# Layer 2 of a two-MLP kernel: pairs of chunks in two phases, the second product also by seven products for eight

## The edit

For each pair there are now two phases. Phase 1 does the seven products of all eight steps one after another, and every tile of the nonlinear step of both chunks is kept on chip (`g_early`, `g_late`, in the freed half of `w_hi`/`w_lo`'s second-weight columns). Phase 2 does the second product of both chunks as seven products of half size too: the (2 chunks x 2 tiles) of g against combinations of `w_out2`, which are made once in the first chunk of layer 2 and stored in DRAM as `w_out2_ops`. In phase 2 the stationary operand is a 128x128 piece of g or of a sum of g tiles, made into high and low parts in a ring of three buffers, and the moving operand is a weight combination of 256 columns. Before, 1,536 matmuls moving 512 columns did the second products of the four pairs; now 2,688 moving 256 columns do. In phase 1 the number of matmuls and their size are as before; three of the seven results now accumulate in PSUM on top of an earlier one, once that has been copied out.

```diff
+    ORDER1 = [1, 2, 6, 4, 7, 5]
+    ORDER2 = [1, 4, 2, 6, 5, 7, 3]
+    RING = 3
+    wo = nc.dram_tensor("w_out2_ops", [NPROD, P, NP, BANK], F32, kind="Internal").ap()
...
 @@ TensorE
-            pair_step(At(NC), NF - 2, At(0), At(0), 0)
+            for f in range(NF - 2, NF):
+                output(At(NC), f, 2)
...
+            def block_product(p, k, sp):
+                n = LOADS * p + NP + k
+                half, turn = load_place(n)
+                name = ORDER2[k]
+                at = used2(p, k, sp) - 1
...
+                pe.wait_ge(ring_ready, at + 1)
+                fresh = name not in (6, 7)
+                for e in range(2):
+                    s = 2 * sp + e
+                    weights = piece(8 * half + s)
+                    w_high, w_low = weights[:, 0:DM // 2], weights[:, DM // 2:]
+                    for m in range(MT):
+                        into = out_banks[name][:, m // 2, m % 2 * (DM // 2):(m % 2 + 1) * (DM // 2)]
+                        hi, lo = [ring[:, at % RING, l, e, m * P:(m + 1) * P] for l in range(2)]
+                        for i, (lhs, rhs) in enumerate(((hi, w_high), (hi, w_low), (lo, w_high))):
+                            mm = nc.tensor.matmul(into, lhs, rhs, start=(fresh and s == 0 and m % 2 == 0 and i == 0),
+                                                  stop=(s == NP - 1 and i == 2), skip_group_check=True)
+                mm.then_inc(ring_used, 1)
+
+            def pair(p):
                 for s in range(NP):
+                    product(p, s, 1)
+                    if s:
+                        product(p, s - 1, 3)
+                    for name in ORDER1[1:]:
+                        product(p, s, name)
+                for k in range(NPROD):
+                    for sp in range(HALF_NP):
+                        block_product(p, k, sp)
+                        if k == 0 and sp == 0:
+                            product(p, NP - 1, 3)
...
 @@ ScalarE
+            def ring_high(p, k, sp):
...
+                nc.scalar.copy(ring[:, at % RING, 0], g_pair(q, sp)).then_inc(ring_hi, 1)
...
 @@ VectorE
+            def ring_low(p, k, sp):
+                at = used2(p, k, sp) - 1
+                q = {1: (0, 0), 4: (1, 1), 2: (0, 1), 6: (1, 1), 5: (0, 0), 7: (1, 0), 3: (0, 1)}[ORDER2[k]]
+                dve.wait_ge(ring_hi, at + 1)
+                nc.vector.tensor_tensor(ring[:, at % RING, 1], g_pair(q, sp), ring[:, at % RING, 0].bitcast(F32),
+                                        ALU.subtract).then_inc(ring_ready, 1)
...
+            def pair(p, more):
+                g = NP * p + NP - 1
+                for s in range(NP):
+                    pair_hidden(p, s)
+                    if p == 0 and s == 0:
+                        take_out(At(NC))
+                h22(p, NP - 1)
+                for sp in range(2):
+                    ring_low(p, 0, sp)
+                bend(g, 1, g_tile(NF - 1, 0))
+                h12(p, NP - 1)
+                bend(g, 2, g_tile(NF - 1, 1))
+                bend(g, 3, g_tile(NF - 2, 1))
+                s3(p, HALF_NP - 1)
+                for k in range(NPROD):
+                    for sp in range(HALF_NP):
+                        if k or sp >= 2:
+                            ring_low(p, k, sp)
+                        if k == 1:
+                            s2(p, sp)
+                        if k == 2:
+                            s1(p, sp)
+                        if k == 3:
+                            s4(p, sp)
+                        if sp == 2 and k == 3:
+                            block_sum(p, 2, p1_o, p1_out, ALU.add, c11_done)
...
+                        if more:
+                            for step, o in {(4, 0): [(diff, T1), (diff, T3)], (4, 1): [(op_low, B11)], (4, 2): [(op_low, B21)],
+                                            (4, 3): [(diff, T2)], (5, 0): [(diff, T4)], (5, 1): [(op_low, T1)],
+                                            (5, 2): [(op_low, B22)], (5, 3): [(op_low, T3)], (6, 0): [(op_low, T2)],
+                                            (6, 1): [(op_low, T4)]}.get((k, sp), []):
+                                step(False, p + 1, o)
+                block_sum(p, 6, u2_o, u4_out, ALU.add, c12_done)
...
 @@ SyncE, beside the first chunk of layer 2
-            load_raw(True, At(0))
+            load_raw(True, 0)
             store_y(At(NC - 1))
-            sp.wait_ge(h_ready, NC * NF)
-            load_wp(0)
-            sp.wait_ge(h_ready, (NC + 1) * NF)
-            load_wp(1)
+            for m in range(MT):
+                sp.wait_ge(y_stored[m], DMA * NC)
+            load_wo(0)
+            load_wo(1)
+            for n in range(NP):
+                if n == NP - 1:
+                    sp.wait_ge(h_ready, (NC + 1) * NF)
+                    load_ops1(0, 0)
+                store_wo(n)
+                if n + 2 < NP:
+                    load_wo(n + 2)
+            for half in range(2):
+                sp.wait_ge(wo_stored[half], DMA * NP)
+            load_ops1(0, 1)
```

More of the change, by code:

```diff
@@ L82, in attention_two_mlps @@
     NPAIR = (NC - 1) // 2
[L83 to L93, removed]
+    B11, B21, T1, B22, T3, T2, T4 = range(7)
+    NPROD = 7
+    PIECE = {1: 0, 2: 1, 4: 2, 5: 3, 6: 4, 7: 5, 3: 6}
+    INPUT = {1: B11, 2: B21, 3: B22, 4: T4, 5: T1, 6: T2, 7: T3}
+    ROLE = {1: 0, 6: 0, 7: 0, 2: 1, 4: 2, 5: 3, 3: 3}
+    ORDER1 = [1, 2, 6, 4, 7, 5]
+    ORDER2 = [1, 4, 2, 6, 5, 7, 3]
+    OPERAND2 = {1: 0, 2: 1, 3: 2, 5: 3, 6: 4, 7: 5, 4: 6}
+    LOADS = NP + NPROD
+    HALF_NP = NP // 2
+    RING = 3
     KV_ORDER = [(0, 0), (0, 1), (1, 0), (0, 2), (1, 1), (0, 3), (1, 2), (1, 3)]
@@ L135, in attention_two_mlps @@
             pass
-        with nc.sbuf_tensor("g_late", [P, NF - 1, CHUNK], F32) as g_late:
+        with nc.sbuf_tensor("raw_first", [P, 10, CHUNK], F32) as raw_first:
+            pass
+        with (nc.sbuf_tensor("ring", [P, RING, 2, 2, CHUNK], F32R) as ring,
+              nc.sbuf_tensor("u3_t", [P, CHUNK], F32) as u3_t):
             pass
@@ L168, in first_tail, with raw_tiles, x_tile, g_tile @@
             return xo_hl[:, 1, :, hp * (S - CHUNK):(hp + 1) * (S - CHUNK)]
[L170 to L176, removed]
+        bank_set = [[ps_a[:, 0, :], ps_a[:, 1, :], ps_h[:, 0, :], ps_h[:, 1, :]], [ps_y[:, m, :] for m in range(MT)]]
+        out_banks = {1: ps_a[:], 6: ps_a[:], 7: ps_a[:], 4: ps_h[:], 2: ps_y[:, 0:2], 3: ps_y[:, 0:2], 5: ps_y[:, 2:4]}
+        p1_t, u2_t = sq_f[:, 0, :], sq_f[:, 1, :]
+        p1_o, p4_o, u2_o, p5_o = [stage[:, i, :].rearrange("p (b t) -> p b t", b=2) for i in range(4)]
+        def raw_tiles(first):
+            if first:
+                return [raw_first[:, 2 * i:2 * i + 2, :] for i in range(5)]
+            return [act_f[:], sq_f[:], raw_right[:, 0:2, :], raw_right[:, 2:4, :], g_early[:, NF - 2:NF, 0:DM]]
+        def x_tile(first, o):
+            r11, r21, r12, r22, t1 = raw_tiles(first)
+            return {B11: r11, B21: r21, T1: t1, B22: r22, T3: r12, T2: r11, T4: r21}[o]
+        def g_tile(f, side):
+            return (g_early, g_late)[side][:, f, DM:2 * DM]
+        def g_pair(q, sp):
+            i, j = q
+            f = 4 * sp + j
+            return (g_early, g_late)[i][:, f:f + 3:2, DM:2 * DM]
         def piece(n):
@@ L182, in pieces, with load_place, slot1, done1 @@
             return xc[:].rearrange("p a l k t -> p (a l k t)")[:, n * BANK:(n + count) * BANK]
[L184 to L196, removed]
+        wo_hl = pieces(0, NPROD).rearrange("p (o l c) -> p o l c", o=NPROD, l=2)
+        def load_place(n):
+            return (n + 1) % 2, n // 2
+        def slot1(n, name):
+            half, turn = load_place(n)
+            return 8 * half + (PIECE[name] if PIECE[name] < 6 else 6 + turn % 2)
+        def done1(p, s, name):
+            at = 8 * NPROD * p
+            if name == 3:
+                return at + (NPROD * (s + 1) + 1 if s + 1 < NP else NPROD * NP)
+            if s == 0:
+                return at + ORDER1.index(name) + 1
+            return at + NPROD * s - 1 + ([1, 3] + ORDER1[1:]).index(name) + 1
+        def used2(p, k, sp):
+            return 4 * NPROD * p + 4 * k + sp + 1
         def q_unit(s):
@@ L240, in attention_two_mlps @@
         wq_stored = [sem(f"wq_stored{i}") for i in range(2)]
+        wo_loaded = [sem(f"wo_loaded{i}") for i in range(2)]
+        wo_sum_done = sem("wo_sum_done")
+        wo_hi_done = sem("wo_hi_done")
+        wo_ready = sem("wo_ready")
+        wo_stored = [sem(f"wo_stored{i}") for i in range(2)]
         raw_loaded = sem("raw_loaded")
@@ new lines, in load_ops2 @@
+            def load_ops2(p, k):
+                n = LOADS * p + NP + k
+                half, turn = load_place(n)
+                for part in range(2):
+                    if k < 2:
+                        sp.wait_ge(product_done, done1(p, NP - 2 + k, 3 if part else 5))
+                    else:
+                        sp.wait_ge(ring_used, used2(p, k - 2, 2 * part + 1))
```

(124 more changed lines are left out.)

401 lines of the change are left out of this document (253 added, 148 removed).

## The program it belongs to

```python
def reference(**kwargs):                      # q, k, v: (8, 8, 576, 64)
    attn_out = _attn_ref(**attn_kwargs)       # attention against keys and values pooled by 8
    x = attn_out.transpose(0, 2, 1, 3).reshape(4608, 512)
    x = _moe_ref(x=x, **moe_kwargs)           # layer 1: relu(x @ w_in)**2 @ w_out, d_ff 2048
    return _moe2_ref(x=x, **moe2_kwargs)      # layer 2

def _moe2_ref(x, w_in, w_out):                # (4608,512) (512,2048) (2048,512)
    h = x @ w_in
    g = np.where(h >= 1, h, np.where(h <= -1, 0.0, (h + 1) ** 2 / 4.0))
    return (g @ w_out).astype(np.float32)
```

## The kernel as it stood

| | before |
|---|---|
| device time, median of 3 | 1713.44 us (1713.36 to 1716.36) |
| profiled execution, its span | 1712.7 us |
| PE (TensorE matmul) busy | 1700.2 us, 99%, 8182 matmuls |
| PEld (weight load) busy | 1373.7 us, 80% |
| DVE (VectorE) busy | 870.7 us, 51% |
| ACT (ScalarE) busy | 689.3 us, 40% |
| POOL (GpSimd) busy | 229.2 us, 13% |
| chain that ended last | PE 96%, DVE 2%, DMA 1%, issue 1% |
| granted TensorE clock | full speed in all 40 slices |

### One profiled run, no edit

One profiled execution on the slowest core, in us unless ns is written; L12 is line 12 of the kernel. 1 busy time (PEld: TensorE's weight loads), 2 busy tenths in 40 slices (PEclk: granted clock), 3 DMA queues, 4 the chain that ended last, 5 costly groups with the idle time before them and its releaser, 6 DMA issues.

```text
span 1712.7 us, 21979 instructions
## 1 busy us (share of the span) xinstructions
PE 1700.2 (99%) x8182; PEld 1373.7 (80%) x8182; DVE 870.7 (51%) x1415; ACT 689.3 (40%) x1213; POOL 229.2 (13%) x255
## 2 busy tenths in 40 slices
PE   9999999999999999999999999999999999999999
PEld 7777777777777777777888788888888888888887
DVE  6664434434344343443544556556555755566552
ACT  5443333333333333333433434444344434444441
POOL 5333313223132231320000000000000000000000
PEclk9999999999999999999999999999999999999999
DMA  6544232233232332324654501333333233233310
GB/s 172 140 137 127 84 97 78 65 100 87 76 97 66 100 87 73 99 67 155 234 210 140 191 1 68 145 117 114 111 129 129 82 146 113 107 113 111 129 68 25
DMA packets 119651, 188.06 MB, mean 110 GB/s; under 512 B 40704, under 2 KB 77056, under 8 KB 114432
## 3 DMA queue, kind: packets, MB, share of 16 engines
q1 hardware_dynamic: 119552, 186.68, 33.5%
HBM read 135.27 MB, written 51.38 MB: 109 GB/s over the span
## 4 chain that ended last, share of the span: by engine, by line
PE 96%; DVE 2%; DMA 1%; issue 1%; ACT 0%; SPq 0%; POOL 0%; ACTq 0%; POOLq 0%
PE ps_y L1289 45%; PE ps_h L1247 25%; PE ps_a L1314 9%; PE ps_h L1314 9%; PE ps_a L1197 2%; PE ps_a L1221 2%; PE ps_a L1234 2%; PE ps_a L1211 1%; DMA wq_raw<-in_moe_w_in 0%; DVE sq_f L930 0%; PE ps_y L1129 0%; DMA xc<-attn_out_hl 0%; ACT act_f L700 0%; PE ps_a L1146 0%; DVE probs L870 0%
## 5 line engine op out<-in xcount | busy, mean ns | idle before, releaser
L1247 PE MATMUL ps_h<-xc,w_hi 128*128 128x512 f32 x1264 | 399.4, 397 | 0.4 <-DMA xc<-attn_out_hl 0.4
L1289 PE MATMUL ps_y<-w_hi,g_hl 128*128 128x512 f32 x1152 | 388.8, 389 | 1.5 <-ACT stage L720 1.5
L1289 PE MATMUL ps_y<-g_hl,w_hi 128*128 128x512 f32 x1152 | 365.6, 398 | 1.7 <-DVE g_hl L934 1.7
L930 DVE TENSOR_TENSOR sq_f<-act_f 128x512 f32<-128x512 f32 x144 | 108.4, 753 | 392.3 <-ACT act_f L700 392.3
L1247 PEld LDWEIGHTS ps_h<-xc,w_hi 128*128 128x128 f32 x1264 | 230.6, 188 | 53.8 <-issue 9.2
L1289 PEld LDWEIGHTS ps_y<-g_hl,w_hi 128*128 128x128 f32 x1152 | 209.5, 188 | 57.2 <-issue 16.7
L1289 PEld LDWEIGHTS ps_y<-w_hi,g_hl 128*128 128x128 f32 x1152 | 216.2, 188 | 46.8 <-DVE w_lo L859 1.9
L1247 PE MATMUL ps_h<-xc,w_lo 128*128 128x512 f32 x632 | 247.3, 391 | 0.0
L1289 PE MATMUL ps_y<-g_hl,w_lo 128*128 128x512 f32 x576 | 225.3, 391 | 0.0
L1289 PE MATMUL ps_y<-w_lo,g_hl 128*128 128x512 f32 x576 | 224.1, 389 | 0.0
L700 ACT ACTIVATE act_f<-ps_h 128x512 f32<-128x512 f32 x144 | 86.0, 597 | 336.5 <-PE ps_h L1247 335.7
(11 more groups left out here) (146 smaller groups left out, 1873.6 us busy)
## 6 DMA issues: line engine op xcount, KB each, us to landing
xc<-w_in_ops SPq DMA_DIRECT2D x32, 1792.0 KB, 7.3
xc<-attn_out_hl SPq DMA_DIRECT2D x32, 512.0 KB, 4.0
attn_out_hl<-xo_hl SPq DMA_DIRECT2D x56, 288.0 KB, 2.2
out<-stage SPq DMA_DIRECT2D x36, 256.0 KB, 3.5
stage<-in_moe_w_in SPq DMA_DIRECT2D x32, 256.0 KB, 3.6
stage<-in_moe_w_out SPq DMA_DIRECT2D x32, 256.0 KB, 4.5
mlp_out_hl<-stage SPq DMA_DIRECT2D x32, 256.0 KB, 2.5
w_in_ops<-wq_hl SPq DMA_DIRECT2D x8, 1024.0 KB, 5.7
```

The lines of the kernel that those rows point to most:

```text
L930: nc.vector.tensor_tensor(sq_f[:, f % 2, :], act_f[:, f % 2, :], act_f[:, f % 2, :], ALU.mult).then_inc(square_done, 1)
L1247: mm = nc.tensor.matmul(ps_h[:, f % 2, :], left[:, f, kd * P:(kd + 1) * P], xc[:, buf, right, kd, :], start=(kd == 0 and n == 0), stop=(kd ...
L1289: mm = nc.tensor.matmul(ps_y[:, m, :], left, right, start=(f == 0 and n == 0), stop=(f == NF - 1 and n == 2))
```

## On the chip

The edit cost 1.2% of the run time.

The kernel after takes 1733.0 us (1731.6 to 1736.8, 4 runs), the kernel before in the same comparison 1713.8 us: ratio 1.0115, 95% interval 1.0101 to 1.0129. The change costs about 19 us. Its profiled execution has a span of 1730.8 us, 18.1 us over the one of before.

The account below looks back on a forecast made before the run. TensorE was taken to bound the pairs, running matmuls without a gap at full clock. Sum: 1713.4 - 24 (matmuls) + 20 (opening gaps) + 4 (VectorE) + 8 (late weights, extra splits) = 1721 us, range 1700 to 1780.

Parts of the forecast that it names:

- The matmuls save 24 us: In the pairs, 1,536 matmuls of 226.2 ns (347 us) go and 2,688 of 120 ns (323 us) come: 24 us less.
- The fear that weight loads with a record of 188 ns could not follow that fast: In phase 2, nothing before loaded 128 columns every 120 ns (record 188 ns); called the worse tail, near 1795 us.
- Two waits at the opening of phase 2: TensorE waits about 2.2 us for the first ring buffer, 2.7 us for the third: 5 us a pair, 20 us.
- VectorE nearly full in the middle of phase 2: In the fourth to sixth product, with a ring of three, it costs perhaps 1 us a pair, 4 us.
- The lead-in, 8 us: First step's weights asked for late, plus extra splits in the first chunk: an estimated 8 us.
- the late weights: First step's weights are asked for 5.4 us of matmuls before use and land in 7.3 us or more.
- gaps half as long: If ScalarE and VectorE run ahead of TensorE, the gaps halve and the time ends near 1703 us.
- 150 ns a matmul: If weight loading slows the new 256-column matmuls to 150 ns each, the time would be near 1795 us.

## Review

### Why the forecast was right in direction and too small

The forecast was 1721 us, 8 us slower; the measured time is 1733 us, 19 us slower. **The two-phase form does save its matmuls, about 29 us, and loses 47 us again to gaps of TensorE and to the half clock that follows them: 27 us at the openings of the second phase, 20 us where the first chunk of layer 2 also makes the weight combinations and hands over to the pairs.** Two steps of the forecast failed: it priced a gap at its length and had no term for the clock behind it (12 us), and it sized the lead-in at 8 us, which measured 20 with its share of that clock. With the openings alone mended (the ring filled during phase 1) the same kernel took 1703.9 us, with the early load of the combinations' first input as well 1696.9 us, against 1713.8 us before.

- *The matmuls save 24 us (120 ns for each of 256 columns, as 226 ns for 512 is 213 plus 13).* Right in kind, and 5 us too small: 29 us. From start to start the matmuls of 512 columns took 226.7 ns, those of 256 columns 117.3 to 120.0 ns. The 13 ns on top are the most that was seen for 256 columns: at half clock, starts 427 and 213 ns apart put the bare columns at 213 and 107 ns of the full clock, so 256 columns had 11 to 13 ns on top. With no wait at the openings all had 117.3 ns, which would have saved 33 us. The fear that weight loads with a record of 188 ns could not follow that fast was empty.
- *Two waits at the opening of phase 2, 2.2 and 2.7 us, 20 us in four pairs.* Right: 2.2 and 2.8 us between starts beyond the usual spacing, 18.4 us of idle time in eight waits. The forecast found them by following VectorE's program order with durations of the kernel before.
- *VectorE nearly full in the middle of phase 2, 4 us.* It cost nothing. VectorE was busy for 35 of 40 us and no matmul waited for it. That three ring buffers even out the order of its work is a likely reason; fewer buffers were not tried.
- *The lead-in, 8 us.* Right in kind and less than half of the size: the first chunk took 14.8 us more, the second step waited another 3.3 us, and the half clock behind that cost 1.6 us. The forecast had the late weights (1.8 and 3.3 us between starts). It had no term for ScalarE standing at a split for a load of 512 KB that began only after the four stores of the last chunk, ahead of the nonlinear step on which TensorE depends (4.8 us between starts). It had none either for the last tile, whose nonlinear step now has only the matmuls of one tile to hide behind (2.1 us), nor for delays of 0.2 to 0.5 us at four tiles between. Putting the splits behind that step gained nothing (1733.2 us), since the wait moved to the weights; starting the load earlier gained 5 us.
- *The missing term: the clock.* The forecast priced a gap at its length. The trace before had the full clock everywhere, and a program that hardly let TensorE idle cannot show what an idle time of 2 us costs. In the kernel after, eight gaps are followed by 3.4 us each at 1.2 GHz, in which TensorE loses 1.5 to 1.6 us: some 7.5 us at the openings and 4.8 us in the lead-in, 12 of the 19 us. With useless matmuls in the waits the clock stayed full there and the pairs took 650 to 651 us instead of 657; with eight pauses of 2.1 us in the kernel before, three were followed by half clock, and the time rose by 24 us for 17 us of idle time.

The terms as measured: -29 (matmuls) + 20 (gaps at the openings) + 7.5 (half clock there) + 0 (VectorE) + 20 (lead-in, with its half clock) = 18.5 us, and the two profiled runs differ by 18.1. The forecast made the matmuls and VectorE 9 us too dear and the lead-in and the clock 20 us too cheap, so part of its nearness is luck. Two of its other cases do not follow from its own terms: gaps half as long take 10 us from 1721 and make 1711, not 1703, and 150 ns a matmul add 81 us and make about 1802, not 1795.

What stays open: why one gap of 2.1 us halves the clock and the next of the same length does not; what sets the spacing of 117.3, 118.7 or 120.0 ns that phase 2 keeps behind its opening (3.7 us in the kernel after); and how much of a median the filling of the gaps really gains (2.4 to 3.0 us in the times, 5.5 to 6.4 us in the traces).

### What to carry to other kernels

When a change cuts a dense stream of matmuls into phases, follow VectorE's and ScalarE's program order across each boundary: the first operand of the new phase should be made during the old one, at a place in that order where nothing on TensorE's path stands behind it. Price each idle time of TensorE of 2 us or more at its length plus the half clock that may follow (here 1.5 to 1.6 us more), even if the trace before shows the full clock throughout. And work put "beside" a stage brings its own chain of load, split and store, which ends in the buffers of the next stage: mending one wait on such a chain moved it to the next wait three times here.

### What the runs showed of the hardware

- The granted clock fell to half behind gaps of TensorE of about 2 us and more (idle 2.0 to 2.6 us at the openings and in the pauses), from the first matmul behind the gap to 1.5 us later, and stayed there for 3.4 us; in the lead-in of other runs it was at half for 6.8 and 10.2 us, with waits among them. The Trainium skill ("TensorE: Matmul & The Clock Gate", section "What's actually happening") names just these two states, full and half, as set by how busy the engine has been; the trace agrees, with 1.2 GHz behind the gaps and 2.4 GHz in the dense stretches. Not every gap did it: behind the same eight openings five, six and two were followed by half clock in three kernels that differ only in their lead-in, and three of eight equal pauses.
- A steady stream with a new 128x128 weight for every matmul started one each 226.7 ns for 512 columns and each 117.3 to 120.0 ns for 256, which is 13 ns and 11 to 13 ns more than half of the 427 and 213 ns between starts at half clock. The same page (section "Back-to-back issue gap") gives N/2.4 + 2.5 ns for a single gap and 131 ns for a sustained 512; neither fits this fp32r stream, and the measurement decides.
- The steady spacing of 256-column matmuls had three levels, 117.3, 118.7 and 120.0 ns, and a pair kept its level through a whole phase 2 of some 80 us at the full clock. Without a wait at the opening it was 117.3 ns in all 20 pairs of five kernels.
- The weight load's record stays at 188 to 191 ns where one starts every 117 to 120 ns. A record's length is not a rate.
